# First expert's weights loaded during the last batch, and 36 dummy turns ahead of the one-hot products

**Profiler page.** How to read it: one execution, slowest core, us unless ns; L and a number is a source line. 1 busy time by engine, 2 the same in 40 slices (tenths; PEclk the granted TensorE clock), 3 DMA queues, 4 the chain that set the end, 5 groups by cost and what they waited for, 6 DMA issues and landing times.

```text
span 779.2 us, 15599 instructions
## 1 busy us (share of the span) xinstructions
PE 735.9 (94%) x4935; PEld 638.4 (82%) x4936; DVE 475.1 (61%) x1061; ACT 357.8 (46%) x783; POOL 203.7 (26%) x377
## 2 busy tenths in 40 slices
PE   4699999999999999999999978999999999999993
PEld 3598888888889989989989957788888888888772
DVE  7689989988637536536535577746555564545221
ACT  2478778777635235235235224543525334252120
POOL 4268888755710000000000001021121212112122
PEclk9999999999999999999999996999999999999997
DMA  7733334332000001001001069543535444311010
GB/s 166 228 80 87 73 81 95 68 79 67 17 16 1 1 1 62 0 0 61 0 0 61 1 211 334 218 155 139 196 111 215 152 173 167 121 40 42 31 45 21
DMA packets 80925, 70.44 MB, mean 90 GB/s; under 512 B 61352, under 2 KB 61352, under 8 KB 80842
## 3 DMA queue, kind: packets, MB, share of 16 engines
q1 hardware_dynamic: 76874, 58.52, 24.5%
q0 software_dynamic: 4000, 11.28, 4.2%
HBM read 59.72 MB, written 11.90 MB: 92 GB/s over the span
## 4 chain that ended last, share of the span: by engine, by line
PE 88%; DVE 5%; SPq 3%; DMA 2%; issue 2%; ACT 1%; POOL 0%; POOLq 0%; DVEq 0%; ACTq 0%
PE sbank L457 25%; PE sbank L1913 11%; PE sbank L1915 11%; PE sbank L1914 11%; PE tbank L887 5%; PE sbank L916 3%; PE sbank L917 3%; PE obank L960 3%; PE obank L887 3%; PE sbank L447 2%; PE obank L966 2%; PE tbank L1898 1%; PE tbank L1938 1%; PE obank L1938 1%; SPq L495 1%
## 5 line engine op out<-in xcount | busy, mean ns | idle before, releaser
L1913 PE MATMUL sbank<-w_high,xsT_h 128*128 x184 | 75.3, 409 | 2.4 <-DVE xsT_l L1834 1.7
L1705 POOL DMA_INDIRECT out_dram<-y,sid x22 | 22.3, 1012 | 211.4 <-DVE y L1874 211.4
L1396 DVE TENSOR_TENSOR w_low<-w_low,w_high (+1 forms) x64 | 74.0, 1219 | 1.3 <-ACT w_high L1774 1.1
L1915 PE MATMUL sbank<-w_low,xsT_h 128*128 x184 | 72.7, 395 | 0.0
L1914 PE MATMUL sbank<-w_high,xsT_l 128*128 x184 | 72.7, 395 | 0.0
L691 ACT ACTIVATE probs<-sbank,nmax 128x128 f32<-128x128 f32 (+3 forms) x128 | 67.4, 534 | 11.2 <-DVE nmax L793 10.7
L1696 POOL DMA_INDIRECT xs<-x_dram,slots x3 | 3.9, 1289 | 260.2 <-DVE slots L1576 254.7
L1913 PE MATMUL sbank<-w_high,hidT_h 128*128 x176 | 71.1, 404 | 0.2
L1774 ACT CAST w_high<-w_low (+1 forms) x64 | 62.3, 1052 | 17.1 <-SPq L1653 17.1
L916 PE MATMUL sbank<-k,q 128*128 128x256 f32 (+1 forms) x192 | 69.0, 371 | 0.8 <-ACT probs L691 0.8
L1915 PE MATMUL sbank<-w_low,hidT_h 128*128 x176 | 68.9, 392 | 0.0
(11 more groups left out here) (281 smaller groups left out, 1981.0 us busy)
## 6 DMA issues: line engine op xcount, KB each, us to landing
w_low<-in_moe_w_dram SPq DMA_DIRECT2D x16, 2048.0 KB, 13.9
k_raw<-in_k_dram SPq DMA_DIRECT2D x32, 128.0 KB, 2.5
q_raw<-in_q_dram SPq DMA_DIRECT2D x32, 128.0 KB, 2.6
v_raw<-in_v_dram SPq DMA_DIRECT2D x32, 128.0 KB, 2.4
x_dram<-x SPq DMA_DIRECT2D x4, 1024.0 KB, 4.4
win_raw<-in_moe_w_in_dram SPq DMA_DIRECT2D x1, 2048.0 KB, 8.2
wsg_raw<-in_moe_w_sg_dram SPq DMA_DIRECT2D x1, 1152.0 KB, 5.8
wout_raw<-in_moe_w_out_dram SPq DMA_DIRECT2D x1, 1024.0 KB, 10.6
```

The lines of the kernel that those rows point to most:

```text
L1396: nc.vector.tensor_sub(w, w.bitcast(F32), piece(w_high, high_place, i).bitcast(F32)).then_inc(wlow_done, 1)
L1913: nc.tensor.matmul(dst, xh, wh, start=first, stop=False)
L1915: return nc.tensor.matmul(dst, xh, wl, start=False, stop=last)
```

**Old kernel.**

| what | before |
|---|---|
| median of 3 runs | 783.2 us |
| the profiled execution's own time / its span | 780.97 / 779.2 us |
| PE, PEld, DVE, ACT, POOL busy | 94%, 82%, 61%, 46%, 26% |
| x2's last logits (PE line 1325) end | 449.7 us |
| SP issues the last store of x2 (lines 1084, 1087) | 453.2 and 454.1 us |
| SP issues experts 0 and 1 (lines 1646, 1648) | 457.9 to 465.1 us |
| ACT's first rounding of weights (line 1774) waits for SP's line 1653, the relay of a landed load | 17.1 us |
| gathers of x2 rows, issue to landing, of all 25: least / median / most | 3.3 / 3.7 / 7.4 us |

**Reference program.**

```python
logits = np.einsum('bsd,de->bse', x, w_gate)                 # E = 8
local_gate = 1.0 / (1.0 + np.exp(-np.einsum('bsd,de->bse', x, w_local).squeeze(-1)))
for b in range(B):
    prev_e = -1
    for s in range(S):
        fresh_e = int(np.argmax(logits[b, s]))
        e = fresh_e if (s == 0 or local_gate[b, s] < 0.5 or prev_e < 0) else prev_e
        prev_e = e
        p = softmax(logits[b, s])
        h = np.maximum(x[b, s] @ w1[e], 0.0)                 # 512 -> 1024
        out[b, s] = p[e] * (h @ w2[e])                       # 1024 -> 512
```

**Patch.** The two transfers of expert 0 are issued earlier on SP: w1 when the logits of the third batch are done, w2 when those of the fourth are. They go to place 0 of the ring, which lies over activations of the gated layer (`xT` and its overlay `x2T_h`). The wait for all stores of x2 ahead of the loads on SP is gone; POOL's own wait for them, ahead of the gathers, stays. Expert 1 is loaded where expert 0 was. The dummy turns ahead of the one-hot products go from 16 to 36.

```diff
+        def load_w1(sp, e):
+            sp.dma_start(w_low[:, e % LOWS, 0:KT * FE].bitcast(F32).rearrange("p (k n) -> p k n", k=KT),
+                         w1[e].rearrange("(k p) n -> p k n", p=P)).then_inc(expert_in[e % LOWS], 16)
+
+        def load_w2(sp, e):
+            sp.dma_start(w_low[:, e % LOWS, KT * FE:WPE].bitcast(F32).rearrange("p (k n) -> p k n", k=FT),
+                         w2[e].rearrange("(k p) n -> p k n", p=P)).then_inc(expert_in[e % LOWS], 16)
...
             sp.sem_inc(x2_stored, 16 * FROM)
-            with sp.Fori(0, B) as b:
+            with sp.Fori(0, B - 1) as b:
                 store_x2(b)
+            sp.wait_ge(logits_mm, 2 * (B - 1))
+            load_w1(sp, 0)
+            sp.wait_ge(logits_mm, 2 * B)
+            load_w2(sp, 0)
+            store_x2(B - 1)
...
-            keep_busy(obank[:, 1, P:2 * P], 16)
+            keep_busy(obank[:, 1, P:2 * P], 36)
             for n in range(ST):
                 pe.wait_ge(routed, marks[f"rows_done{n}"])
...
-            sp.wait_ge(x2_stored, 16 * (FROM + 2 * B))
             sp.wait_ge(logits_turned, B)
 
             def load(e):
-                place = w_low[:, e % LOWS, :].bitcast(F32)
-                sp.dma_start(place[:, 0:KT * FE].rearrange("p (k n) -> p k n", k=KT),
-                             w1[e].rearrange("(k p) n -> p k n", p=P)).then_inc(expert_in[e % LOWS], 16)
-                sp.dma_start(place[:, KT * FE:WPE].rearrange("p (k n) -> p k n", k=FT),
-                             w2[e].rearrange("(k p) n -> p k n", p=P)).then_inc(expert_in[e % LOWS], 16)
+                load_w1(sp, e)
+                load_w2(sp, e)
...
-            load(0)
             load(1)
             relay(0)
             relay(1)
```

**Estimate beforehand.** A chain of short steps up to the first expert product, not PE's throughput, was taken as the bound. First product 4.4 us sooner (gather, one-hot products) plus 1 us of clock made 5.4 us: 777.8 us, 775.9 to 780.2 for 8 in 10.

**Effect.** Faster: a run takes 0.67% less time than it did.

| | before | after |
|---|---|---|
| median of 4 runs each, same chip | 783.06 us (781.2 to 783.35) | 778.44 us (775.46 to 779.16) |
| ratio after to before | | 0.9933, 95% interval 0.9912 to 0.9953 |
| profiled execution's own time / its span | 780.97 / 779.2 us | 778.85 / 776.9 us |

By the ratio the kernel became faster by 0.67%, which is 5.2 us of 783; the two medians lie 4.6 us apart. The predicted 777.8 us lies 0.6 us from the measured median.

The account below looks back on a forecast made before the run.

Parts of the forecast that it names:

- a shorter gather: First gather of rows: with expert 0 loaded early the queues are quiet, so it takes about 3.3 us instead of 6.85.
- earlier one-hot products: Before the list of slots: 36 turns bring 2.4 GHz back, so the 20 products end about 1 us sooner.
- a faster clock in the first slot: First slot: with less idle time PE may keep 2.4 GHz; up to 1.7 us was lost, 1 us counted.
- a chain of short waits whose gain reaches the end: One-hot products to first expert product: short steps bind, not PE's throughput; PE work nearly without gaps follows, so gains last.
- Expert 1's 4 MB: Only load after the last store: issued at about 455 us, in by about 470, ahead of the gather.
- The first product: First expert product, at 483.3 us before: starts at about 479, some 4.4 us sooner.
- ACT would have rounded long before: Expert 0's weights: ACT's rounding is long done, so DVE's low parts can start at once after the one-hots.
- DVE's low parts: After the one-hots: 4.6 us of DVE work, starting at once and just done when the rows come.
- the 44 turns behind the products would stand before the gathered rows: If the clock stays low, the 44 turns (7.35 us before) delay the rows; gain shrinks to about 3.5 us.
- The feared delay by early loads: Strongest slower case, with the clock not returning: loads delay last store and gather, about 785 us; slower given 0.04.

**Why the prediction was right.**

The predicted time, 777.8 us, stood against a measured median of 778.44 us, ratio 0.9933 (0.9912 to 0.9953). The sum of 5.4 us had three terms: a shorter gather (about 3.5 us), earlier one-hot products (1 us) and a faster clock in the first slot (1 us). From the last logits to the end of the first slot two profiles of the changed kernel give 3.85 and 4.99 us. That the total came so close is in part luck: the first two terms came out smaller and the third larger, and the prediction did not see that the gain hung on a second wait.

**The main cause.** Expert 0's early load does two things at once, and the whole gain needs both: no transfer runs beside the first gather of rows (3.85 us instead of 6.85), and ACT has rounded expert 0's weights before the rows come (done at 468.3 us instead of 480.7, with rows at 480 to 481). The rows then reach TensorE with little idle time before them, and it keeps 2.4 GHz through the first slot (5.77 us instead of 7.37). Four kernels, all with 36 dummy turns, hold the four combinations (ratios to the kernel before on the same chip; the kernel with the report held back ran on another chip than the other three):

| | rounding as late as before | rounding early |
|---|---|---|
| queues full during the gather | 0.9989 (0.9973 to 1.0005), the 36 turns alone | 0.9990 (0.9977 to 1.0003), the change with expert 1's 4 MB transferred a second time |
| queues quiet | 0.9968 (0.9954 to 0.9983), the change with the report that expert 0 has landed held back until the slots are named | 0.9940 (0.9921 to 0.9958), the change itself, run again |

Early rounding alone shows no gain, quiet queues alone about half of it. All eight profiles agree that next to nothing moved behind this stretch: from the end of the first slot to the end of the span they have 288.4 to 288.8 us.

**That the stretch is a chain of short waits whose gain reaches the end** held: 288.5 us remained after the first slot, before and after.

**The gather, 3.3 us instead of 6.85.** Right in its cause and near in size: it took 3.85 us in the first profile of the changed kernel and 3.99 in the second, a gain of 3.0 and 2.9 us. Expert 1's 4 MB were in by about 474 us, some 4 us later than forecast, but still ahead of the gather at 476.42. With 4 MB put back beside it, it took 7.49 us. The first product was forecast 4.4 us sooner; counted from the last logits it came 2.3 and 3.4 us sooner. The Trainium skill says in "DMA: Bandwidth & Descriptors", section "Queues, rings and completion order", that a DMA engine takes turns between its queues packet by packet. The trace agrees: in the run with the second transfer the gather landed at 480.9 us, while the queues still moved 393 GB/s from 486 to 487 us, so it didn't wait for the end of that transfer.

What the prediction did not price is the second bound. It read the gather's 6.85 us from the chain of waits, which names only the wait that ends last, and said in passing that ACT would have rounded long before. That held, but as a second effect of the early load, which the sum did not price. In the kernel before ACT was busy with the rounding until 480.71 us and idle for only 1.08 us before it took the turned rows. Without the early rounding most of the gather's 3 us would have turned into a wait for ACT. With the report of expert 0 held back, the turned rows waited for ACT until 30.75 us after the last logits (32.09 before the change), and the ratio was 0.9968 (0.9954 to 0.9983). With expert 1 loaded behind the gathers, expert 0 where it was, and 16 turns, it was 0.9988 (0.9975 to 1.0001); why that kernel kept still less is open. DVE's low parts were done when the rows came, as forecast (480.28 us, and the rows were turned from 480.32).

**The 36 turns and faster one-hot products, 1 us.** The size was nearly right locally, but it wasn't shown in the total. From DVE's first one-hots to the list it took 4.67 us instead of 5.56. In the changed kernel the way was another than forecast: the clock did not return before the one-hots came. The 36 turns ended 1.5 us after the first of them, and products at 2.17 us instead of 4.50 made up for it. With the 36 turns alone it went as forecast: the granted clock was 1.00 from 468 us on, and the list came 0.95 us sooner. In the total the term can't be seen: with the early loads and 16 turns the ratio was 0.9941 (0.9925 to 0.9958), with 36 turns, beside it on the same chip, 0.9940 (0.9921 to 0.9958). In the profiles the 36 turns bring the end of the first slot 0.2 or 1.4 us nearer to the last logits (37.39 us with 16 turns; 37.17 and 36.03 in two profiles with 36). The prediction feared that the 44 turns behind the products would stand before the gathered rows if the clock stayed low. With 16 turns they did, and the loss was under 1 us; those 44 turns also kept TensorE busy until it could turn the rows.

**The clock in the first slot, 1 us counted.** Too small: 1.6 us (7.37 to 5.77 us). It does not need the 36 turns: the first slot ran in 5.77 us with the early loads and 16 turns as well. It was slow wherever TensorE stood idle longer: for 1.1 us ahead of turning the rows and 1.7 us behind it in the kernel before, where the change has 0.4 and 1.7; for 3.6 us ahead of it with the turns alone (7.32 us), 4.0 us with the second transfer (8.44 us), and for 4.0 us behind it with the rounding held back (7.39 us). That the idle time is the reason is argued from these profiles; no run changed it alone.

**What went the other way.** In the first profile of the changed kernel the clock had also fallen early in the routing and cost 1.3 us there (12 dummy turns took 2.76 us instead of 1.47). It was in none of the seven other profiles, four of them of kernels with the same early load, so the early load does not bring it each time; what brought it there is not shown. The feared delay by early loads did not show in the total: the last store of x2 took 8.7 us to land instead of 4.4, but nobody waited for it, since the gather starts some 20 us after it was issued.

**What to carry to other kernels.**

The chain of waits shows the wait that ended last; before a cut in it is priced, look at what the next engine was doing when that wait ended, for a second bound one microsecond behind took half of the gain here. A large transfer that runs beside a small gather on the critical path costs here nearly what the gather itself takes (3.0 to 3.6 us on 3.85); moving it to where nothing waits pays twice if its data are also needed early. And idle time of TensorE has a second price: after the longer waits here the work behind ran at half clock, so removing a wait can give back more than its length.

**What the runs showed of the hardware that was not expected.**

- The time at which the same work reached its last logits varied from 449.54 to 452.57 us over eight profiles whose work ahead of that point is nearly the same, while everything behind the first slot agreed within 0.45 us. Of these 3 us up to 1.8 are already there at attention's first products with V (42.27 to 44.10 us), while its first scores start at 29.6 to 29.9 us in all of them. Differences of a few tenths of a per cent between single profiles should be read from a common event, not from the span.
- An expert's 4 MB, issued at about 458 us, when the last store of x2 had landed, were reported 15 us later whether another 4 MB stood behind them or not (457.89 to 473.03 us, and 458.22 to 472.92 us). Taking away traffic that queues behind a transfer did not bring it in sooner.
- The 20 one-hot products left the granted clock where they found it: at 0.50 in the kernel before, where it rose only during the 44 dummy turns behind them (0.80 from 477 to 478 us), and at 1.00 in the change, where the 36 turns ahead of them had brought it back (0.72 from 471 to 472 us).
